# Attention with a ones column for the sums, and the sink columns of a head gathered and multiplied once

## The chip, the cores and the metric

One core of a Trainium2 chip runs the whole program: attention, then two mixture-of-experts layers. The metric is the device time of one execution in microseconds (us), lower is better. Comparisons use the median of several executions; what is read from a profile comes from one execution, and belongs to that execution's own time.

## The reference, cut to what matters

Attention has batch 4, 8 heads, 768 positions, head size 64. Each query sees the first 4 positions (the sinks) and a causal window of 128. Its output feeds the gate and the experts of the next layers, which the change does not touch.

```python
scores = scale * q @ k.T
keep = (pos[None, :] < 4) | ((rel >= 0) & (rel < 128))
scores = np.where(keep, scores, -1e9)
a = np.exp(scores - scores.max(-1, keepdims=True))
a = a / (a.sum(-1, keepdims=True) + 1e-9)
out = a @ v
```

## The kernel before, in words

There are 32 heads, worked through as 16 pairs (`PAIRS`), each pair being heads a = 0 and a = 1. A head has `QB` = 6 query blocks of 128 rows, so a pair has `G` = 12 blocks, g = 0 to 11; i = g % 6 is the block in its head. Each engine has its own loop over pairs and, inside, over g; nothing but semaphores and the order written in these loops sets the order of the work. The last pair is written out, the others are a hardware loop (on VectorE the first is written out too).

A block sees three groups of keys: the previous 128, its own 128, and the 4 sinks, which lie as columns 128 to 131 of a row of 260 scores. For i = 0 there is one group of 128 columns; for i = 1 the sinks are in the previous block already; for i of 2 and more all three count.

For block g the work is:

1. `scores` on TensorE (L730): two fp32r products into one of three PSUM banks. It waits for `qk_split` at the first block of a head, that is, for GpSimd.
2. `mask_scores` on VectorE (L1257): adds the mask and keeps the row maximum, two buffers.
3. `exps` on ScalarE (L1052): exp into one of two `probs` buffers, and through `accum_out` the row sum into a column of `prob_sum[a]`. This is a second instruction, ACTIVATION_READ_ACCUMULATOR, in the trace.
4. `transpose_probs` on TensorE (L741, L743): two transposes of 128 x 128, and for i of 2 and more a third one, of the columns 128 to 255, whose first four are the sinks. Into one of two PSUM banks.
5. `copy_probs` (L1060 on ScalarE for even g, L1264 on VectorE for odd g): from PSUM to `probs_t`, up to 384 columns.
6. `outputs` on TensorE (L755, L757, L758, L760): an fp32 product with 64 columns of V for each group of keys, the third one with `v_sink`, whose rows behind the first four are zero. An fp32 product appears as two instructions in the trace.

TensorE's step g is: transposes of g, scores of g + 3, outputs of g - 1, and at steps 3 and 6 the transposes of x (L770), at 4 and 7 the gate products (L776). VectorE's step g is: mask of g + 2, the copy if g is odd, then `normalize` of the previous pair's head 1 at g = 1 and of head 0 at g = 7. `normalize` adds 1e-9 to the six sums (L1269), drains (L1270), takes reciprocals (L1271), waits for the outputs, for the previous store of x (`x_stored`) and for the transposes of x (`xt_ready`), and multiplies (L1277) the output bank into `x_pair`. ScalarE's step g is: exp of g + 1, the copy if g is even, at steps 4 and 10 the cast of the next pair's K to its high part (L1064, L1065), at 5 and 11 that of Q (L1069). Behind each K cast GpSimd subtracts (`low_qk`, L520, L521, then L526 for Q) to make the low parts that the scores of the next pair need.

SP issues the loads and stores in a fixed order per pair: q and k of head 1 (4 issues, L364 and L365), the store of x of the pair before (L388), V and `v_sink` of head 0 (L368, L369), q and k of head 0, V and `v_sink` of head 1. V's load for head a waits until `pv_done` says that the outputs of that head are complete. A V load is 128 rows of 1536 contiguous bytes.

When the last pair is over, ScalarE writes three tables for the next stage (L1092 to L1094) and copies the last transposes of x (L1096); VectorE adds the last logits (L1327), from which the routing of the first mixture starts. At the beginning GpSimd sets up masks and constants; `consts_ready` (L491) releases the other engines.

Of the kernel before, what the change touches and what calls it, by code (L numbers as in the profile page):

```python
# [13 lines left out]
P = 128  # L14
# [4 lines left out]
def attention_then_two_moes(nc, qT, kT, v, mod_id, mod_bias, wg1, w1a, w2a, wg2_t, w1b, w2b, out):  # L19
# [18 lines left out]
    SB = 3  # L38
    HALF = 65536.0
# [13 lines left out]
    with ctx:  # L53
# [21 lines left out]
        zero = sb("zero", [P, 1])  # L75
        neg_ones = sb("neg_ones", [P, P], BF16)
# [121 lines left out]
        with ExitStack() as early:  # L198
            def sb_early(name, shape, dt=F32):
                return early.enter_context(nc.sbuf_tensor("sb_" + name, shape, dt))  # L200


            q_raw = [sb_early(f"q_raw{a}", [P, S]) for a in range(2)]
            k_raw = [sb_early(f"k_raw{a}", [P, S]) for a in range(2)]


            q_hl = [sb_early(f"q_hl{a}", [P, S], F32R) for a in range(2)]
            kh = [sb_early(f"kh{a}", [P, QB, P + SINK], F32R) for a in range(2)]
            kl = [sb_early(f"kl{a}", [P, QB, P + SINK], F32R) for a in range(2)]
            v_sb = [sb_early(f"v{a}", [P, QB, D]) for a in range(2)]  # L210
# [46 lines left out]
        pv_done = sem("pv_done")  # L257
        normed = sem("normed")
# [101 lines left out]
        def _(sp):  # L360
# [92 lines left out]
        def _(pool):  # L453
# [8 lines left out]
            pool.memset(zero[:], 0.0)  # L462
            pool.iota(col_i[:], pattern=[[1, P]], base=0, channel_multiplier=0)
# [240 lines left out]
        def _(pe):  # L704
# [28 lines left out]
            def transpose_probs(n, g):  # L733
                i = g % QB
                pe.wait_ge(exp_done, n * G + g + 3)

                pe.wait_ge(pt_copied[g % 2], n * QB + g // 2 + 1)
                t = probs_ps[g % 2]
                for c in range(min(i + 1, 2)):
                    at = c * (P + SINK)  # L740
                    mm = pe.transpose(t[:, c * P:(c + 1) * P], probs[g % 2][:, at:at + P], ident[:])  # L741
                if i >= 2:
                    mm = pe.transpose(t[:, 2 * P:3 * P], probs[g % 2][:, P:2 * P], ident[:])  # L743
                mm.then_inc(pt_ready, 1)

            def outputs(n, g):
                a, i = g // QB, g % QB
                if i == 0:
                    pe.wait_ge(v_loaded[a], n * 32 + 32)
# [3 lines left out]
                o = o_ps[a][:, i * D:(i + 1) * D]  # L753
                if i == 0:
                    mm = pe.matmul(o, probs_t[g % 2][:, 0:P], v_sb[a][:, 0], start=True, stop=True)  # L755
                else:
                    pe.matmul(o, probs_t[g % 2][:, 0:P], v_sb[a][:, i - 1], start=True, stop=False)  # L757
                    mm = pe.matmul(o, probs_t[g % 2][:, P:2 * P], v_sb[a][:, i], start=False, stop=i < 2)  # L758
# [21 lines left out]
            def pair(n, last):  # L780
                for g in range(G):
                    transpose_probs(n, g)
                    if not (last and g + SB >= G):
                        scores(n, g + SB)
                    if g >= 1:
                        outputs(n, g - 1)
                    if g in (3, 6):
                        transpose_x(n, g // 3 - 1)
                    if g in (4, 7):
                        gate_x(n, g // 3 - 1)  # L790
                outputs(n, G - 1)
# [4 lines left out]
            with pe.Fori(0, PAIRS - 1) as n:  # L796
                pair(n, False)
            pair(PAIRS - 1, True)
# [241 lines left out]
        def _(act):  # L1040
# [4 lines left out]
            def exps(n, g):  # L1045
                a, i = g // QB % 2, g % QB
# [3 lines left out]
                if i == 0:  # L1050
                    act.wait_ge(normed, n * 2 + g // QB + 1)
                act.activation(probs[g % 2][:, 0:width(g)], masked_scores[g % 2][:, 0:width(g)], ACT.Exp,  # L1052
                               bias=neg_max[g % 2][:], scale=-1.0, accum_out=prob_sum[a][:, i:i + 1]
                               ).then_inc(exp_done, 1)

            def copy_probs(n, g):
                act.wait_ge(pt_ready, n * G + g + 3)
                act.wait_ge(pv_done, n * G + g + 1)
                w = min(g % QB + 1, 3) * P
                act.copy(probs_t[g % 2][:, 0:w], probs_ps[g % 2][:, 0:w]).then_inc(pt_copied[0], 1)  # L1060

# [9 lines left out]
            def pair(n, last):  # L1071
                for g in range(G):
                    if not (last and g + 1 >= G):
                        exps(n, g + 1)
                    if g % 2 == 0:
                        copy_probs(n, g)

# [10 lines left out]
            with act.Fori(0, PAIRS - 1) as n:  # L1088
                pair(n, False)
            pair(PAIRS - 1, True)  # L1090
# [143 lines left out]
        def _(dve):  # L1234
# [25 lines left out]
            def copy_probs(n, g):  # L1260
                dve.wait_ge(pt_ready, n * G + g + 3)
                dve.wait_ge(pv_done, n * G + g + 1)
                w = min(g % QB + 1, 3) * P
                dve.tensor_copy(probs_t[g % 2][:, 0:w], probs_ps[g % 2][:, 0:w]).then_inc(pt_copied[1], 1)  # L1264

            def normalize(n, a):

                dve.wait_ge(exp_done, n * G + (a + 1) * QB + 2)
                dve.tensor_scalar(prob_sum[a][:], prob_sum[a][:], 1e-9, None, ALU.add)  # L1269
                dve.drain()  # L1270
                dve.reciprocal(prob_sum[a][:], prob_sum[a][:])  # L1271
                dve.drain()
                dve.wait_ge(pv_done, n * G + (a + 1) * QB + 2)

                dve.wait_ge(x_stored, n * 16 + 16)
                dve.wait_ge(xt_ready, n * 2 + 3)
                dve.tensor_tensor(x_pair[:, :, a * D:(a + 1) * D],  # L1277
                                  o_ps[a][:, 0:QB * D].rearrange("p (i d) -> p i d", d=D),
# [13 lines left out]
            def pair(n, first, last):  # L1292
                for g in range(G):
# [4 lines left out]
                    if g == 1 and not first:  # L1298
                        normalize(n - 1, 1)
                    if g in (3, 6):  # L1300
                        copy_x(n, g // 3 - 1)
                    if g in (5, 8):
                        add_logits(n, g // 3 - 1)
                    if g == QB + 1:
# [451 lines left out]
```

## Time and profile before

| What | Value |
|---|---|
| median of 3 executions | 1039.8 us (1039.06 to 1044.46) |
| profiled execution, its own time | 1039.01 us |
| its span, first to last instruction | 1037.3 us |
| mean granted TensorE clock | 0.953 |
| TensorE busy (matmul) | 930.9 us, 90% |
| VectorE, ScalarE, GpSimd busy | 58%, 44%, 47% |
| exp, L1052, 192 times | 94.3 us, 491 ns each |
| transposes L741, 352 times | 75.8 us, 290 ns each |

The span is the time between the first and the last instruction; the execution's own time is 1.7 us more. Busy times overlap: a matmul's record includes the latency of the array, so the distance between the starts of successive matmuls, not their length, tells what one costs. The granted clock is given in parts of full speed. Attention takes about the first 280 us, in which the clock is at full speed. Shares are over the whole span unless a window is named.

### The profile page before, as it was taken

To read this page: it belongs to the slowest core of one execution; us is meant where nothing else is said; L and a number is where in the kernel's file an instruction comes from. 1 tells how busy PE (TensorE), PEld (TensorE's weight loads), DVE (VectorE), ACT (ScalarE), POOL (GpSimd) and SP (SyncE) were. 2 spreads that over 40 slices of the span, in tenths; PEclk is the share of its full clock that TensorE was granted. 3 is DMA by queue.
4 is the path that set the end of the run, shared out by engine and by line. 5 is a ranking of instruction groups with operands and counts; after the bars stand their busy time and mean duration, and the time that the engine had idled before them with its cause. 6 is when DMAs were issued, how large, how long until landed. Compare 5 with 4: busy or idle time off the path is not lost.

```text
span 1037.3 us, 21500 instructions
## 1 busy us (share of the span) xinstructions
PE 930.9 (90%) x6490; PEld 804.9 (78%) x6491; DVE 602.6 (58%) x1916; ACT 458.5 (44%) x1012; POOL 491.5 (47%) x454
## 2 busy tenths in 40 slices
PE   4999999999749999999999995338999999999997
PEld 4888989889637888887788884227888888888996
DVE  3767666676665665557555656687555565554210
ACT  4767777677533333335333343013353433533531
POOL 7544454444115222225322226045786966867661
PEclk9999999999959999999999998558999999999999
DMA  8555655555155111115211110052533325434510
GB/s 220 138 144 144 159 144 138 144 139 134 39 195 180 51 41 51 41 41 175 68 41 41 49 43 31 4 193 82 176 141 131 121 102 178 143 127 146 174 46 31
DMA packets 56322, 113.74 MB, mean 110 GB/s; under 512 B 7072, under 2 KB 23584, under 8 KB 56288
## 3 DMA queue, kind: packets, MB, share of 16 engines
q1 hardware_dynamic: 47152, 86.18, 27.9%
q0 software_dynamic: 9136, 27.12, 7.5%
q8 instruction: 20, 0.33, 0.1%
q14 instruction: 14, 0.11, 0.0%
HBM read 93.50 MB, written 19.78 MB: 109 GB/s over the span
## 4 chain that ended last, share of the span: by engine, by line
PE 75%; issue 6%; DVE 5%; POOL 4%; DMA 4%; DVEq 4%; POOLq 1%; ACT 1%; ACTq 0%; SPq 0%
PE ps_bank L1009 5%; PE ps_bank L993 5%; PE ps_bank L863 4%; PE ps_bank L865 4%; PE ps_bank L1011 4%; PE ps_bank L1010 4%; PE ps_bank L864 4%; PE ps_bank L995 4%; PE ps_bank L994 4%; PE ps_bank L845 4%; PE ps_bank L843 4%; PE ps_bank L844 4%; PE ps_bank L741 4%; PE ps_bank L730 3%; PE ps_bank L758 3%
## 5 line engine op out<-in xcount | busy, mean ns | idle before, releaser
L1052 ACT ACTIVATE sb_probs<-sb_masked,sb_neg_max 128x260 f32<-128x260 f32 (+1 forms) x192 | 94.3, 491 | 66.8 <-DVE sb_neg_max L1257 62.1
L520 POOL TENSOR_TENSOR sb_kl<-sb_k_raw,sb_kh 128x768 fp32r<-128x768 f32 x32 | 58.7, 1835 | 121.8 <-ACT sb_kh L1065 121.6
L1483 DVE CUSTOM_DVE_ANT_0 sb_own_products<-ps_bank,sb_wg_rows 128x512 f32<-128x512 f32 x108 | 70.1, 686 | 70.5 <-ACT ps_bank L1131 67.7
L605 POOL TENSOR_TENSOR sb_w2l<-sb_w_raw,sb_w2h 128x1024 fp32r<-128x1024 f32 x44 | 105.2, 2408 | 5.0 <-ACT sb_w2h L1108 2.5
L1257 DVE CUSTOM_DVE_ANT_0 sb_masked<-ps_bank,sb_mask 128x260 f32<-128x260 f32 (+1 forms) x192 | 75.8, 401 | 34.9 <-PE ps_bank L730 31.4
L657 POOL TENSOR_TENSOR sb_w1l<-sb_w_raw,sb_w1h 128x1024 fp32r<-128x1024 f32 x32 | 75.7, 2390 | 42.7 <-ACT sb_w1h L1103 42.5
L993 PE MATMUL ps_bank<-sb_xh,sb_w1h 128*128 128x384 f32 x256 | 91.2, 356 | 0.6 <-DVE sb_xl L1542 0.6
L843 PE MATMUL ps_bank<-sb_w1h,sb_xh 128*128 128x512 f32 x208 | 85.2, 410 | 4.9 <-DVE sb_w1l L1463 3.2
L863 PE MATMUL ps_bank<-sb_w2h,sb_hh 128*128 128x512 f32 x208 | 86.4, 416 | 0.3 <-POOL sb_w2l L605 0.3
L995 PE MATMUL ps_bank<-sb_xh,sb_w1l 128*128 128x384 f32 x256 | 86.4, 338 | 0.0
L994 PE MATMUL ps_bank<-sb_xl,sb_w1h 128*128 128x384 f32 x256 | 86.3, 337 | 0.0
L741 PE MATMUL ps_bank<-sb_ident,sb_probs 128*128 128x128 f32 x352 | 75.8, 290 | 8.1 <-ACT sb_probs L1052 8.1
L845 PE MATMUL ps_bank<-sb_w1h,sb_xl 128*128 128x512 f32 x208 | 82.0, 394 | 0.0
L844 PE MATMUL ps_bank<-sb_w1l,sb_xh 128*128 128x512 f32 x208 | 81.7, 393 | 0.0
L865 PE MATMUL ps_bank<-sb_w2h,sb_hl 128*128 128x512 f32 x208 | 81.5, 392 | 0.0
L864 PE MATMUL ps_bank<-sb_w2l,sb_hh 128*128 128x512 f32 x208 | 81.1, 390 | 0.0
L1009 PE MATMUL ps_bank<-sb_w2h,sb_hh 128*128 128x512 f32 x192 | 80.0, 417 | 0.0
L730 PE MATMUL ps_bank<-sb_kh,sb_q_hl 128*128 128x260 f32 (+1 forms) x192 | 69.6, 363 | 10.9 <-POOL sb_q_hl L526 10.9
L1011 PE MATMUL ps_bank<-sb_w2h,sb_hl 128*128 128x512 f32 x192 | 75.2, 392 | 0.0
L1010 PE MATMUL ps_bank<-sb_w2l,sb_hh 128*128 128x512 f32 x192 | 75.1, 391 | 0.0
L573 POOL DMA_INDIRECT y_logits<-sb_logits_row,sb_put_at x27 | 26.5, 982 | 93.3 <-DMA sb_x_in<-x_rows,sb_gather_at 86.1
L1103 ACT CAST sb_w1h<-sb_w_raw 128x1024 fp32r<-128x1024 f32 x44 | 42.9, 1056 | 59.6 <-DMA sb_w_raw<-w1b 43.3
(306 smaller groups left out, 2525.5 us busy)
## 6 DMA issues: line engine op xcount, KB each, us to landing
sb_w_raw<-w1b SPq DMA_DIRECT2D x8, 2048.0 KB, 8.7
sb_w_raw<-w2b SPq DMA_DIRECT2D x8, 2048.0 KB, 11.2
sb_q_raw<-qT SPq DMA_DIRECT2D x64, 192.0 KB, 3.6
sb_k_raw<-kT SPq DMA_DIRECT2D x64, 192.0 KB, 3.7
sb_v<-v_tiles SPq DMA_DIRECT2D x32, 192.0 KB
x_rows<-sb_x_pair SPq DMA_DIRECT2D x16, 384.0 KB, 3.7
sb_w_raw<-w1a SPq DMA_DIRECT2D x3, 2048.0 KB, 9.1
sb_w_raw<-w2a SPq DMA_DIRECT2D x3, 2048.0 KB, 10.0
```

The source lines that it names most:

```text
L741: mm = pe.transpose(t[:, c * P:(c + 1) * P], probs[g % 2][:, at:at + P], ident[:])
L843: pe.matmul(hp, xh[:, c, 0:P], w1h[:, c, cols], start=(c == 0), stop=False)
L844: pe.matmul(hp, xh[:, c, 0:P], w1l[:, c, cols], start=False, stop=False)
L845: mm = pe.matmul(hp, xl[:, c, 0:P], w1h[:, c, cols], start=False, stop=(c == DC - 1))
L863: pe.matmul(y_ps[:], hh1[:, f], w2h[:, f], start=(f == 0), stop=False)
L864: pe.matmul(y_ps[:], hh1[:, f], w2l[:, f], start=False, stop=False)
L865: mm = pe.matmul(y_ps[:], hl1[:, f], w2h[:, f], start=False, stop=(f == FC - 1))
L993: pe.matmul(hp, w1h[:, c, cols], xh[:, c], start=(c == 0), stop=False)
L994: pe.matmul(hp, w1h[:, c, cols], xl[:, c], start=False, stop=False)
L995: mm = pe.matmul(hp, w1l[:, c, cols], xh[:, c], start=False, stop=(c == DC - 1))
L1009: pe.matmul(yp, hh[:, f, rows], w2h[:, f], start=(f == 0), stop=False)
L1011: mm = pe.matmul(yp, hl[:, f, rows], w2h[:, f], start=False, stop=(f == FC - 1))
```

## The change

The row sums are no longer accumulated by the exp. V gets a 65th column of ones, so each output product gives the sum of its probabilities as a 65th output column; `normalize` reads the six sums from the output bank, writes sum + 1e-9 to PSUM beside them, and takes the reciprocals from there. All six output blocks of a head are one accumulation in a PSUM bank: only the first product of the head has `start=True`, and none but the new last one stops it.

The sinks are treated once per head. `probs` now has a buffer for each of the six blocks. When the exps of a head are done, ScalarE gathers the four sink columns of blocks 2 to 5 into `sink_probs` (128 x 16, `keep_sinks`), TensorE turns them once (`transpose_sinks`, behind the transposes of the next head's first block), ScalarE copies the 16 x 128 result (`copy_sinks`), and one product with 260 columns adds the sink part to the four blocks (`add_sinks`): its other operand, `v_sink`, has for block b the sink values in rows 4b to 4b + 3, and zeros elsewhere, with a ones column of the same pattern (`own_block`). This product stands one step later, at step 7 for head 0, at step 1 of the next pair for head 1; for the last head all of it stands behind the last outputs. The third transpose and the third product of a block are gone, and the copies are 256 columns at most.

So `normalize` moves from step 1 to 2 and from 7 to 8, the transposes of x to steps 4 and 7, the gate products to 5 and 8, the sums of logits to 6 and 9. SP's V load for a head waits for `sinks_added`, writes V in pieces of 256 bytes (64 of each 65 columns), and loads the sink values four times, into the four blocks. GpSimd's setup gets two selections, a drain, and a few small writes. The first pair is now written out on TensorE and ScalarE too.

```diff
-        probs = [sb(f"probs{a}", [P, 2 * P + SINK]) for a in range(2)]
-        v_sink = [sb(f"v_sink{a}", [P, D]) for a in range(2)]
+        sink_t = sb("sink_t", [SB4 * SINK, P])
+        sink_probs = sb("sink_probs", [P, SB4 * SINK])
+        v_sink = [sb(f"v_sink{a}", [SB4 * SINK, SB4, D + 1]) for a in range(2)]
+            v_sb = [sb_early(f"v{a}", [P, QB, D + 1]) for a in range(2)]
+            probs = sb_early("probs", [P, QB, 2 * P + SINK])
...
             def load_v(a, pair):
-                sp.dma_start(v_sb[a][:].rearrange("p t d -> p (t d)"), v[pair * 2 + a]).then_inc(v_loaded[a], 16)
-                sp.dma_start(v_sink[a][0:SINK], v[pair * 2 + a, 0:SINK, 0:D]).then_inc(v_loaded[a], 16)
+                sp.dma_start(v_sb[a][:, :, 0:D], v[pair * 2 + a].rearrange("p (t d) -> p t d", d=D)).then_inc(v_loaded[a], 16)
+                for b in range(SB4):
+                    sp.dma_start(v_sink[a][b * SINK:(b + 1) * SINK, b, 0:D], v[pair * 2 + a, 0:SINK, 0:D]
+                                 ).then_inc(v_loaded[a], 16)
...
-                sp.wait_ge(pv_done, n * G + (a + 1) * QB + 2)
+                sp.wait_ge(sinks_added, n * 2 + a + 1)
                 load_v(a, n + 1)
...
+            pool.affine_select(out=own_block[:], in_=own_block[:], compare_op=ALU.is_ge, fill=0.0, base=0,
+                               pattern=[[-SINK, SB4]], channel_multiplier=1)
+            pool.drain()
+            pool.affine_select(out=own_block[:], in_=own_block[:], compare_op=ALU.is_ge, fill=0.0, base=SINK - 1,
+                               pattern=[[SINK, SB4]], channel_multiplier=-1)
+            for a in range(2):
+                pool.memset(v_sb[a][:, :, D:], 1.0)
+                pool.tensor_copy(v_sink[a][:, :, D], own_block[:])
...
-                if i >= 2:
-                    mm = pe.transpose(t[:, 2 * P:3 * P], probs[g % 2][:, P:2 * P], ident[:])
+                if turn_sinks:
+                    mm = transpose_sinks(n * 2 + g // QB)
                 mm.then_inc(pt_ready, 1)
+            def transpose_sinks(heads):
+                pe.wait_ge(sinks_kept, heads)
+                return pe.transpose(probs_ps[0][0:SB4 * SINK, 2 * P:3 * P], sink_probs[:], ident[:])
+            def add_sinks(n, a):
+                pe.wait_ge(sinks_copied, n * 2 + a + 1)
+                pe.matmul(o_ps[a][:, 2 * (D + 1):QB * (D + 1)], sink_t[:], v_sink[a][:].rearrange("p b d -> p (b d)"),
+                          start=False, stop=True).then_inc(sinks_added, 1)
...
-                if i >= 2:
-                    mm = pe.matmul(o, probs_t[g % 2][:, 2 * P:3 * P], v_sink[a][:], start=False, stop=True)
...
-                if i == 0:
-                    act.wait_ge(normed, n * 2 + g // QB + 1)
-                act.activation(probs[g % 2][:, 0:width(g)], masked_scores[g % 2][:, 0:width(g)], ACT.Exp,
-                               bias=neg_max[g % 2][:], scale=-1.0, accum_out=prob_sum[a][:, i:i + 1]
-                               ).then_inc(exp_done, 1)
+                act.activation(probs[:, g % QB, 0:width(g)], masked_scores[g % 2][:, 0:width(g)], ACT.Exp,
+                               bias=neg_max[g % 2][:], scale=-1.0).then_inc(exp_done, 1)
...
+            def keep_sinks(n, a):
+                act.wait_ge(exp_done, n * G + (a + 1) * QB + 2)
+                act.copy(sink_probs[:].rearrange("p (b s) -> p b s", s=SINK), probs[:, 2:QB, P:P + SINK]).then_inc(sinks_kept, 1)
+            def copy_sinks(n, a):
+                act.wait_ge(pt_ready, n * G + (a + 1) * QB + 3)
+                act.wait_ge(sinks_added, n * 2 + a)
+                act.copy(sink_t[:], probs_ps[0][0:SB4 * SINK, 2 * P:3 * P]).then_inc(sinks_copied, 1)
...
-                dve.wait_ge(exp_done, n * G + (a + 1) * QB + 2)
-                dve.tensor_scalar(prob_sum[a][:], prob_sum[a][:], 1e-9, None, ALU.add)
+                sums = o_ps[a][:, 0:QB * (D + 1)].rearrange("p (i d) -> p i d", d=D + 1)
+                share = o_ps[a][:, QB * (D + 1):QB * (D + 2)]
+                dve.wait_ge(sinks_added, n * 2 + a + 1)
+                dve.tensor_scalar(share, sums[:, :, D], 1e-9, None, ALU.add)
...
```

## Rows read from the trace of the kernel before

**Rows 1.** Windows, six pairs: busy us per engine, granted clock, DMA share, GB/s.

```profile
98.30:196.00 97.70, 93.27 (x794) 87.94 (x794) 67.88 (x240) 69.66 (x218) 46.24 (x37) 1.00 0.57 145
```

**Rows 2.** Chain of waits in one pair: start us, us, what.

```profile
131.57 1.70 DVEq L1270
...
135.85 0.11 PE ps_bank L743
...
136.37 0.22 PE ps_bank L758 x2
```

**Rows 3.** Timeline around that drain: start us, us, engine, line, operation.

```profile
131.42 0.42 DVE L1264 COPY sb_probs_t<-ps_bank 128x256 f32<-128x256 f32 x1
...
131.43 1.82 POOL L526 TENSOR_TENSOR sb_q_hl<-sb_q_raw,sb_q_hl 64x768 fp32r<-64x768 f32 x1 [0.16 <-issue]
...
131.75 1.52 DVE L1269 TENSOR_SCALAR sb_prob_sum<-sb_prob_sum 128x6 f32<-128x6 f32 x1
```

**Rows 4.** Timeline of TensorE in the same pair.

```profile
133.38 0.32 PE L730 MATMUL ps_bank<-sb_kh,sb_q_hl 128*128 128x128 f32 x1 [0.28 <-POOL sb_q_hl L526]
...
134.44 0.55 PE L770 MATMUL ps_bank<-sb_ident,sb_x_pair 128*128 128x128 f32 x3
...
135.42 0.44 PE L741 MATMUL ps_bank<-sb_ident,sb_probs 128*128 128x128 f32 x2 [0.43 <-ACT sb_probs L1052]
```

**Rows 5.** Timeline from T(10) to S(6) of the next pair.

```profile
143.53 0.44 PE L741 MATMUL ps_bank<-sb_ident,sb_probs 128*128 128x128 f32 x2
...
144.49 0.84 ACT L1064 CAST sb_kh<-sb_k_raw 128x768 fp32r<-128x768 f32 x1
...
147.70 1.82 POOL L526 TENSOR_TENSOR sb_q_hl<-sb_q_raw,sb_q_hl 64x768 fp32r<-64x768 f32 x1 [0.16 <-issue]
...
149.65 0.32 PE L730 MATMUL ps_bank<-sb_kh,sb_q_hl 128*128 128x128 f32 x1 [0.28 <-POOL sb_q_hl L526]
```

**Rows 6.** Groups by form, ScalarE, same six pairs: count, busy us, mean ns.

```profile
L1052 ACT ACTIVATION_READ_ACCUMULATOR sb_probs<-sb_masked,sb_neg_max 128x1 f32 x73 | 13.7, 188 | 0.0
...
L1060 ACT COPY sb_probs_t<-ps_bank 128x384 f32<-128x384 f32 x24 | 11.5, 479 | 3.7 <-PE ps_bank L743 2.0
...
L1060 ACT COPY sb_probs_t<-ps_bank 128x128 f32<-128x128 f32 x13 | 3.4, 259 | 0.0
...
L1065 ACT CAST sb_kh<-sb_k_raw 128x24 fp32r<-128x24 f32 x12 | 2.5, 212 | 0.0
```

**Rows 7.** Timeline of SP's queue, two of its issues.

```profile
131.01 0.28 SPq L369 DMA_DIRECT2D sb_v_sink<-v_tiles  x1
...
133.44 0.51 SPq L364 DMA_DIRECT2D sb_q_raw<-qT  x1
```

**Rows 8.** Page, DMA issues: count, KB each, median us to landing.

```profile
x_rows<-sb_x_pair SPq DMA_DIRECT2D x16, 384.0 KB, 3.7
```

**Rows 9.** Busy time in two windows, the first with a store of x.

```profile
135.00:140.00 5.00, 4.58 (x43) 4.59 (x43) 2.70 (x12) 4.46 (x15) 2.44 (x3) 1.00 0.85 224
...
143.00:147.00 4.00, 4.00 (x38) 3.94 (x36) 2.38 (x10) 3.85 (x12) 1.49 (x1) 1.00 0.75 191
```

**Rows 10.** Timeline of the start.

```profile
5.07 0.28 POOL L482 TENSOR_SCALAR_AFFINE_SELECT sb_before<-sb_before 128x128 bf16<-128x128 bf16 x1
...
8.99 1.80 POOL L520 TENSOR_TENSOR sb_kl<-sb_k_raw,sb_kh 128x768 fp32r<-128x768 f32 x1
...
22.71 0.83 ACT L1064 CAST sb_kh<-sb_k_raw 128x768 fp32r<-128x768 f32 x1 [1.74 <-DMA sb_k_raw<-kT]
```

**Rows 11.** Timeline of the end of attention.

```profile
274.35 2.75 ACT L1092 CAST sb_rows_in<-sb_col 128x3072 bf16<-128x3072 f32 x1
...
276.04 0.39 PE L760 MATMUL ps_bank<-sb_v_sink,sb_probs_t 128*128 128x64 f32 x2
...
278.47 0.48 ACT L1096 COPY sb_probs_t<-ps_bank 128x384 f32<-128x384 f32 x1
...
279.87 0.20 DVE L1327 TENSOR_TENSOR sb_logits<-sb_logits,ps_bank 128x48 f32<-128x48 f32 x1 [1.66 <-PE ps_bank L806]
```

More of the change, by code:

```diff
@@ L38, in attention_then_two_moes @@
     SB = 3
+    SB4 = QB - 2
     HALF = 65536.0
@@ L257, in attention_then_two_moes @@
         pv_done = sem("pv_done")
+        sinks_kept = sem("sinks_kept")
+        sinks_copied = sem("sinks_copied")
+        sinks_added = sem("sinks_added")
         normed = sem("normed")
@@ L462, in _ @@
             pool.memset(zero[:], 0.0)
+            pool.memset(own_block[:], 1.0)
             pool.iota(col_i[:], pattern=[[1, P]], base=0, channel_multiplier=0)
@@ L740, in transpose_probs @@
                     at = c * (P + SINK)
[L741 to L743 removed]
+                    mm = pe.transpose(t[:, c * P:(c + 1) * P], probs[:, i, at:at + P], ident[:])
+                if turn_sinks:
+                    mm = transpose_sinks(n * 2 + g // QB)
                 mm.then_inc(pt_ready, 1)
+            def transpose_sinks(heads):
[5 more added lines that the diff above has]
+                          start=False, stop=True).then_inc(sinks_added, 1)
             def outputs(n, g):
@@ L778, in gate_x, with pair @@
                 mm.then_inc(part_logits, 1)
-            def pair(n, last):
+            def pair(n, first, last):
                 for g in range(G):
-                    transpose_probs(n, g)
+                    transpose_probs(n, g, g == QB or g == 0 and not first)
                     if not (last and g + SB >= G):
                         scores(n, g + SB)
+                    if g == 1 and not first:
+                        add_sinks(n - 1, 1)
+                    if g == QB + 1:
+                        add_sinks(n, 0)
                     if g >= 1:
                         outputs(n, g - 1)
-                    if g in (3, 6):
+                    if g in (4, 7):
                         transpose_x(n, g // 3 - 1)
-                    if g in (4, 7):
+                    if g in (5, 8):
                         gate_x(n, g // 3 - 1)
@@ L795, in _ @@
             pe.wait_ge(params_loaded, 16 * (2 + MODS))
-            with pe.Fori(0, PAIRS - 1) as n:
-                pair(n, False)
-            pair(PAIRS - 1, True)
+            pair(0, True, False)
+            with pe.Fori(1, PAIRS - 1) as n:
+                pair(n, False, False)
+            pair(PAIRS - 1, False, True)
+            pe.wait_ge(pt_copied[0], PAIRS * QB + 1)
+            transpose_sinks(PAIRS * 2).then_inc(pt_ready, 1)
+            add_sinks(PAIRS - 1, 1)
             transpose_x(PAIRS, 0)
@@ L1069, in high_q, with pair @@
                 act.copy(q_hl[a][:], q_raw[a][:]).then_inc(q_hi, 1)
-            def pair(n, last):
+            def pair(n, first, last):
                 for g in range(G):
@@ L1074, in pair @@
                         exps(n, g + 1)
+                    if g == QB:
+                        copy_sinks(n, 0)
+                    if g == 0 and not first:
+                        copy_sinks(n - 1, 1)
                     if g % 2 == 0:
                         copy_probs(n, g)
+                    if g in (QB - 1, G - 1):
+                        keep_sinks(n, g // QB)
                     if g in (4, 10) and not last:
@@ L1087, in _ @@
             exps(0, 0)
-            with act.Fori(0, PAIRS - 1) as n:
-                pair(n, False)
-            pair(PAIRS - 1, True)
+            pair(0, True, False)
+            with act.Fori(1, PAIRS - 1) as n:
+                pair(n, False, False)
+            pair(PAIRS - 1, False, True)
+            copy_sinks(PAIRS - 1, 1)
             act.copy(row_of, col[:].unsqueeze(2).to_broadcast([P, P, NT]))
@@ L1297, in pair @@
                         copy_probs(n, g)
-                    if g == 1 and not first:
+                    if g == 2 and not first:
                         normalize(n - 1, 1)
-                    if g in (3, 6):
+                    if g in (4, 7):
                         copy_x(n, g // 3 - 1)
-                    if g in (5, 8):
-                        add_logits(n, g // 3 - 1)
-                    if g == QB + 1:
+                    if g in (6, 9):
+                        add_logits(n, g // 3 - 2)
+                    if g == QB + 2:
                         normalize(n, 0)
```

25 lines of the change are left out of this document (11 added, 14 removed).

## The prediction

> **What bounds the kernel now.** Notation: T(g), S(g), O(g) are TensorE's transposes, scores and outputs of block g of a pair (g = 0 to 11); step g is one turn of its loop. First the busy time of the attention stage: TensorE is busy 95% of it, ScalarE 71%, VectorE 69%, GpSimd 47%, the DMA engines 57%, at a granted clock of 1.00 [rows 1]. So TensorE's work is the first candidate and every fp32 instruction removed from it counts; but 5% of idle says that something else is on the path too. The chain of waits for one pair shows both: a stretch in which VectorE waits 1.70 us at the drain of L1270, and otherwise TensorE instructions laid end to end, one fp32 transpose per 0.11 us and one fp32 output product (two instructions) per 0.22 us [rows 2]. The timeline of one pair shows what that drain is: the 128x6 addition of L1269, SBUF to SBUF, takes 1.52 us and ends at 133.27, just as GpSimd's subtraction, started 0.32 us before it, ends (133.25); the copy ahead of it, which reads PSUM, begins 0.01 us before that subtraction and takes 0.42 us beside it [rows 3]. The idle time on TensorE that follows: its x transposes start at 134.44 and take 0.34 (three by 0.11), T(4) starts at 135.42, 0.64 us later, because exp was late behind the normalization [rows 4].
>
> I cut the period of a pair, 16.27 us (S(6) at 133.38 and at 149.65 [rows 4, 5]), in two stretches. **A**, from T(10) at 143.53 to S(6) of the next pair at 149.65, is 6.12 us and is set by T(10), ScalarE's copy, its cast of K at 144.49, and GpSimd's subtractions, the last from 147.70 to 149.52; TensorE waits at S(6) [rows 5]. **B**, from S(6) to T(10), is 16.27 - 6.12 = 10.15 us and is TensorE's own work plus the 0.64 us.
>
> **The change part by part, in B.** Removed: the third transposes of T(4), T(5), T(8), T(9), 4 x 0.11, and the sink products of O(2) to O(5) and O(8), 5 x 0.22: 1.54 us [rows 2]. Added: one transpose of the gathered sinks at step 6, 0.11, and one product of 260 fp32 columns at step 7. No row has so wide an fp32 product. From below, it is no cheaper than two of the 64-column kind's instructions, 0.22 us; from above, if time goes with columns, 0.22 x 260/64 = 0.90. A transpose streams 128 columns in 0.11, so by columns 260 in one instruction take 0.22 and the two take 0.45 [rows 2]; I take 0.45 since 128 is the nearest width. The Trainium skill (FP8 and Floating Point Precision, TensorE Precision Notes) says true fp32 takes four passes; as an estimate from that, 4 x 260 columns at 2.4 GHz are 0.43 us, and the sum would be the same. The two new semaphore waits of TensorE cost together about 0.1, as the step from a transpose to the next product does where nobody is late. The 65th column of each output is within 0.22 x 1/64, nothing.
>
> **The drain.** The new addition reads and writes PSUM, the reciprocal reads PSUM. The PSUM copy that ran beside GpSimd's subtraction was not held up [rows 3], so I take 0.64 as gone, with 0 as the other end. The same comes out by the Trainium skill (VectorE: DVE Perf Modes, Why PSUM operands drop a tier): the two-port mode needs SBUF at both ends, so this addition would no longer compete for the port that GpSimd holds. What is late next in its place: with normalization one block later, mask(5) is queued behind it, and T(5) needs it a whole step afterwards; that covers about 1.2 us. B becomes 10.15 - 1.54 - 0.64 + 0.11 + 0.45 + 0.1 = 8.63 us.
>
> **In A.** TensorE sheds 4 x 0.11 + 3 x 0.22 = 1.10 and gains 0.56, but it waits for GpSimd at S(6) anyway, so this is hidden, the 260-column product of head 1 (step 1) too. The chain itself gets shorter by one transpose (0.11) and by the narrower copy: 384 columns take 0.48 and 128 take 0.26 [rows 6], so 256 take about 0.37, 0.11 less. Gathering the sinks (16 columns; a 24-column cast takes 0.21) comes behind the K cast in ScalarE's queue, and the removed accumulator reads, 0.19 for each exp, pay for it [rows 6]. Against this, at step 8 VectorE does mask(10), the two small operations, the multiplication, then mask(11), and exp(11) stands ahead of that copy on ScalarE: I work out that the copy is about 0.2 late. A is 6.12 - 0.22 + 0.2 = 6.1. Period 14.73; gain 1.54 per pair, 15 times: 23.1. The last pair, with no GpSimd work, gains B's 1.5 and, behind T(10), 2 x 0.11 + 3 x 0.22 - 0.11 = 0.8. Together 25.4 us.
>
> **SP's queue and DMA.** A V load goes from 1 + 1 to 1 + 4 issues; one sink issue takes 0.28, with its gap about 0.38, so SP is 1.15 us longer at it per head [rows 7]. V(n,1) now waits for the product at step 1 of the next pair, ahead of the loads of q/k head 1 and of the store of x. The q/k loads are needed some 3 us after they land, V(n,1) at step 7, some 2 us after; the store is the close one. Counted from T(0): the product ends at about 2.3, five V issues take 2.0, four q/k issues 2.5 (0.51 each and a gap [rows 7]), the store's own set-up 0.5: issued at 7.3 to 7.4, landed 3.7 later [rows 8], at 11.1. The multiplication of head 0 at step 8 (T(8) at 9.4 and 1.7 of VectorE's queue) wants it at 11.1 too. I count it as just covered. Transfer time: in a window that holds only the four q/k loads of a head (191 GB/s x 4 us = 0.76 MB) the DMA engines are busy 0.75 x 4 = 3.0 us, and in one with the store besides 0.85 x 5 = 4.25, so the store's 768 pieces of 512 B cost about 1.3 us [rows 9]. V becomes 768 pieces of 256 B per head: between its share by bytes (a quarter of 3.0, about 0.7) and the store's 1.3. Nothing waits for either. Total DMA share goes from 57% to about 70%. The Trainium skill (DMA: Bandwidth & Descriptors, Specifications) speaks against the change here: line rate needs at least 512 B, below that the engine reads, modifies and writes; doubling the 1.3 gives 2.6 us per head, still under the free time. No row of before has a large transfer of such pieces.
>
> **Start.** GpSimd's own setup runs right up to its first subtraction at 8.99, which the first score waits for. Two more selections at 0.28 each, overlapped to about 0.25 [rows 10], their drain, a memset and four tiny writes: about 1.1 us, on the path. SP's six more V issues (2.3 us) stand ahead of the parameters, the gate rows and the q/k loads of pair 1, for which ScalarE already waited 1.74 us at 22.71 [rows 10]. That queue is filled with 2 MB of gate rows, so part of the 2.3 is hidden: I take 1.2, between 0 and 2.3. Start: 2.3.
>
> **End.** Behind the last O(11), which starts at 276.04, come now the transpose, ScalarE's copy, the product, and only then normalization. ScalarE's copies of the tables began at 274.35 and its copy of x at 278.47, 4.12 us later; VectorE's last sum of logits at 279.87 is 1.40 behind that [rows 11]. Now the tables stand behind the sink copy, which starts 0.4 us and is over 0.6 us after O(11) ends (276.26). So the logits come at 276.26 + 0.63 + 4.12 + 1.40 = 282.4 instead of 279.87: 2.5 us lost, and normalization itself (about 2 us later) hides under it. From there on all is as before.
>
> Sum: 25.4 - 2.3 - 2.5 = 20.6. The profiled execution took 1039.01 for a span of 1037.3; 1018.4 by it. The median of the runs shown, 1039.8, is 0.8 above it: 1019.2, so **1019**.
>
> **Rivals.** (1) The store of x is late. The multiplication of head 0 waits for it, VectorE stands, mask(11) and exp(11) wait and with them ScalarE's copy, K cast and GpSimd. For it: my slack is zero. Against: nothing ever waited on it before, and the loads ahead of it are short. At 0.7 us per pair it gives back 11: 1030. (2) The addition still waits for GpSimd: about 1.0 us at step 2, of which 0.6 reach T(5): 9 us, 1028. Against: the copy in rows 3. (3) More gain: if GpSimd's chain does not limit A and the product is at its lower end, A is 5.0, B is 8.4: 1.3 us more per pair, about 1000; half of that, 1009. Against: TensorE's wait at S(6) in each pair. (4) Slower than before: V in 256 B pieces makes DMA the bound. Now the engines are busy 0.57 x 16.27 = 9.3 us per pair, 1.4 of it V; 7.9 + 2c reaches 16.3 at c = 4.2 us per head, three times the store's price. At c = 5 the period is 17.9, 1.6 longer than before for 15 pairs, with start and end 4.8: about 1068; at c = 4.5 about 1053. It decides from c = 4.2. (5) The gain is lost in waits that I do not see, as three engines hand each block on in 1.2 us and two stand above 69%: about 1038.
>
> **How the numbers follow.** My forecast 0.50 (own range 1011 to 1028), rival 1 0.20 (1027 to 1036), rival 2 0.05, rival 3 0.10 (1000 to 1011), rival 4 0.07, rival 5 0.08. A change of 0.5%, 5 us, is what can be told from none. Faster: 0.50 + 0.17 + 0.05 + 0.10 = 0.82; same 0.03 + 0.08 = 0.11; slower 0.07. The range 1008 to 1036 leaves out rival 4, half of 5 and half of 3, some 0.16.
>
> **What would show it.** The addition at 0.2 us or less in all 32 cases, and no 1.70 us drain; S(6) still waiting for GpSimd; a period near 14.7; a product of about 0.45 us; the multiplication at step 8 not waiting for SP's store; the logits of the end 6.2 us behind the last O(11); the first subtraction at about 10.1. It is wrong if T(1) to T(11) wait for ScalarE's exp by more than 0.5 us in a pair, if the DMA share passes 0.9, or if the period does not change.

## The result, and the profile after

| | before | after |
|---|---|---|
| median of the runs timed in turn on one chip | 1042.59 (1038.65 to 1046.91) | 1036.93 (1032.15 to 1040.10) |
| ratio | | 0.9946, 95% interval 0.9930 to 0.9963 |
| the profiled execution's own time | 1039.01 | 1038.64 |
| its span | 1037.3 | 1036.9 |
| store of x of the first pair issued at | 38.87 | 51.43 |
| store of x of the last pair issued at | 277.05 | 273.74 |
| last sum of logits | 279.87 | 278.09 |

The kernel became faster by 0.54%, about 5.7 us. The forecast was 1019 us, 20.6 us less than the 1039.01 and 1039.8 that it started from, with a range of 1008 to 1036. The direction was right, the size was not: 1036.93 lies above the range.

The profiled executions differ by only 0.4 us, so they don't show the 5.7 us of the medians: the one before is among the shortest of its kernel (1038.65 to 1046.91), the one after lies above the median of its own. They show where a gain of this size is made and lost. Between the first and the last store of x, 15 periods, the changed kernel takes 222.31 us and the one before 238.18: 15.87 gained. Ahead of the first store 12.56 are lost, behind the last store 1.53 up to the logits and about 1.4 in all that follows. 15.87 - 12.56 - 1.53 - 1.4 = 0.4.

The clock lines of the two pages first (slices of 1/40 of the span, digits in tenths), before and after, then the packets after:

```profile
PEclk9999999999959999999999998558999999999999
```

```profile
PEclk9599999999759999999999998557999999999999
...
DMA packets 77570, 113.84 MB, mean 110 GB/s; under 512 B 32416, under 2 KB 44832, under 8 KB 77536
```

The second digit of the clock line, 5 where before it was 9, is the main finding. The loads in small pieces are as predicted: 32416 packets under 512 B instead of 7072. Now the steady pairs. A window over seven of them (length, then busy us and instructions of PE, PEld, DVE, ACT and POOL, granted clock, DMA share, GB/s):

```profile
99.49:204.81 105.32, 101.93 (x800) 90.47 (x800) 67.71 (x281) 74.41 (x197) 53.57 (x42) 1.00 0.64 157
```

Against [rows 1], TensorE is busy 97% instead of 95%, the DMA share is 0.64 instead of 0.57, and a pair takes 105.32 / 7 = 15.05 us instead of 97.70 / 6 = 16.28.

The chain of waits of the changed kernel through TensorE's middle stretch (start, length, what) goes from one TensorE instruction to the next:

```profile
127.95 0.77 PE ps_bank L803 x6
128.72 0.16 PE ps_bank L759
128.88 0.11 PE ps_bank L767
128.99 0.24 PE ps_bank L748 x2
129.24 0.17 PE ps_bank L786 x2
129.41 0.22 PE ps_bank L787 x2
...
130.09 0.63 PE ps_bank L772 x2
```

The drain of L1270 in [rows 2] is gone, the transpose of the sinks costs 0.11, the product of 260 columns 0.63. S(6) starts at 125.03 and T(10) at 133.64: stretch B takes 8.61 us, predicted 8.63. Around the end of B stands a wait that was not there before (timeline of step 8: start, length, engine, operation, and in brackets the idle time ahead of it with what ended it):

```profile
132.28 0.17 DVE L1321 TENSOR_SCALAR ps_bank<-ps_bank 128x6 f32<-128x6 f32 x1
...
133.44 0.56 DVE L1327 TENSOR_TENSOR sb_x_pair<-ps_bank,sb_prob_sum 128x384 f32<-128x384 f32 x1 [0.71 <-DMA x_rows<-sb_x_pair]
...
134.72 0.44 PE L786 MATMUL ps_bank<-sb_v,sb_probs_t 128*128 128x65 f32 x2 [0.46 <-DVE sb_probs_t L1314]
```

The addition takes 0.17 us instead of 1.52 [rows 3]. But the multiplication waits 0.71 us for the store of x; VectorE's mask and copy stand behind it, and TensorE idles 0.46 for that copy. This idle time lies behind T(10), so stretch A pays for it: the next S(6) starts at 140.17, and A is 6.53. The waits view from 40 to 250 us (in total, times, longest) says that this is the rule:

```profile
DVE sb_x_pair L1327 <- DMA x_rows<-sb_x_pair: 7.1, 12, 0.7
```

Then the start. TensorE's timeline, and the loads on SP's queue:

```profile
23.98 0.80 PE L803 MATMUL ps_bank<-sb_wg,sb_x_pair_t 128*128 128x8 f32 x6
29.30 0.47 PE L759 MATMUL ps_bank<-sb_ident,sb_probs 128*128 128x128 f32 x1 [4.52 <-ACT sb_probs L1084]
...
13.53 4.05 SPq L390 DMA_DIRECT2D sb_wg_rows<-wg_t  x8
17.63 0.54 SPq L371 DMA_DIRECT2D sb_q_raw<-qT  x1
```

The loads of q and k of pair 1 stand behind the eight loads of gate rows and are issued from 17.63 on, 3.7 us later than before (13.93). ScalarE's cast of K waits 5.4 us for them, not 1.74 [rows 10]:

```profile
ACT sb_kh L1106 <- DMA sb_k_raw<-kT: 5.4, 1, 5.4
```

That cast stands in ScalarE's queue ahead of an exp. So TensorE, which had been busy nearly without a gap, idles 4.52 us (before: 0.93), and this is what its granted clock does (the last three columns are the clock, the DMA share and GB/s):

```profile
20.00:25.00 5.00, 4.78 (x34) 4.68 (x33) 2.00 (x9) 0.88 (x2) 2.02 (x6) 1.00 1.06 304
25.00:30.00 5.00, 0.70 (x3) 0.63 (x4) 0.19 (x1) 2.00 (x6) 0.97 (x1) 0.92 0.93 202
30.00:35.00 5.00, 5.00 (x21) 4.10 (x21) 1.71 (x8) 1.80 (x7) 2.85 (x3) 0.50 0.07 17
...
45.00:50.00 5.00, 5.00 (x23) 4.33 (x23) 2.42 (x10) 1.39 (x4) 0.00 (x0) 0.50 0.26 51
50.00:55.00 5.00, 5.00 (x35) 4.98 (x35) 2.05 (x8) 3.45 (x10) 3.38 (x3) 0.69 0.91 226
55.00:60.00 5.00, 5.00 (x41) 4.35 (x40) 3.37 (x16) 2.46 (x7) 0.46 (x1) 1.00 0.20 45
```

In 25 to 30 TensorE does 0.70 us of work. From 30 to 50, in the two windows left out as in those shown, though busy 5.00 of each 5 us, it runs at 0.50, the lower of its two levels (1.2 instead of 2.4 GHz), with 21 to 27 matmuls in 5 us where it does 37 to 46 at 1.00 (55 to 75 us). The kernel before, in the windows from 20 to 30:

```profile
20.00:25.00 5.00, 4.07 (x38) 3.93 (x36) 2.23 (x9) 2.77 (x7) 2.65 (x5) 1.00 0.99 218
25.00:30.00 5.00, 4.51 (x40) 4.24 (x40) 4.08 (x14) 2.90 (x11) 2.56 (x3) 1.00 0.33 90
```

So a wait that is 3.7 us longer goes with a first store that is 12.6 us late: the rest is a stretch of over 20 us at half speed. Its end falls behind the first store, and the next store is another 3.1 us late (18.14 us behind the first, where the later pairs take 15.02).

### The profile page after: what moved, and what is told of

It is laid out like the page before. It is cut to its first block, busy times and chain, and to the rows that moved or that the text cites. A ratio compares the mean times of both kernels' runs of the same rounds, so it can differ in the third digit from the quotient of the medians.

```text
span 1036.9 us, 20971 instructions
## 1 busy us (share of the span) xinstructions
PE 929.5 (90%) x6202; PEld 791.7 (76%) x6203; DVE 577.2 (56%) x1916; ACT 443.4 (43%) x884; POOL 492.2 (47%) x461
## 2 busy tenths in 40 slices
DMA packets 77570, 113.84 MB, mean 110 GB/s; under 512 B 32416, under 2 KB 44832, under 8 KB 77536
## 4 chain that ended last, share of the span: by engine, by line
PE 69%; DMA 7%; issue 6%; DVE 5%; POOL 4%; ACT 3%; SPq 3%; POOLq 2%; DVEq 1%; ACTq 0%
PE ps_bank L1028 5%; PE ps_bank L1044 5%; PE ps_bank L1046 4%; PE ps_bank L898 4%; PE ps_bank L900 4%; PE ps_bank L1045 4%; PE ps_bank L899 4%; PE ps_bank L1030 4%; PE ps_bank L1029 4%; PE ps_bank L880 4%; PE ps_bank L878 4%; PE ps_bank L879 4%; PE ps_bank L759 3%; PE ps_bank L930 2%; PE ps_bank L748 2%
## 5 line engine op out<-in xcount | busy, mean ns | idle before, releaser
L748 PE MATMUL ps_bank<-sb_kh,sb_q_hl 128*128 128x260 f32 (+1 forms) x192 | 72.4, 377 | 6.5 <-POOL sb_q_hl L544 6.5
```

## The experiments

Each ratio is against the kernel before, timed in turn on the same chip. Of each profile the issue times of the store of x are read: the first, and the period as a mean over eleven pairs in the middle (before: 38.87 and 16.26; after: 51.43 and 15.02).

### The gate rows behind the loads of pair 1

In the changed kernel SP issues q and k of pair 1, both heads, ahead of the eight broadcasts of gate rows:

```diff
-            for e in range(E):
-                sp.dma_start(wg2_rows[:, e], wg2_t[e:e + 1].to_broadcast([P, DM])).then_inc(wg2_loaded, 16)
...
             load_next_qk(0, 0)
-            load_beside(0, True, False)
+            load_next_qk(0, 1)
+            for e in range(E):
+                sp.dma_start(wg2_rows[:, e], wg2_t[e:e + 1].to_broadcast([P, DM])).then_inc(wg2_loaded, 16)
+            load_beside(0, True, False, False)
```

> The changed kernel, with SP issuing the q/k loads of pair 1 ahead of the eight broadcasts of gate rows (2 MB). Theory A (the lost gain went at the start: the q/k loads stand behind six more V issues and the 2 MB, ScalarE waits 5.4 us for K, TensorE idles 4.5 us and its granted clock is at half from about 30 to 52 us): the wait and the half clock both go, about 11 us faster than the changed kernel, near 1026. Theory B (the start costs only its wait and something else, as the steady period, eats the gain): 3 to 4 us faster, 1033, and the half clock stays.

Measured: 1024.46 us, ratio 0.9839 (0.9813 to 0.9864), against 0.9946 for the changed kernel: 1.07%, 11 us. First store at 39.69 instead of 51.43, period 15.04. The granted clock of the same stretch:

```profile
20.00:25.00 5.00, 5.00 (x40) 4.98 (x39) 2.40 (x10) 3.37 (x9) 3.59 (x7) 1.00 1.00 252
25.00:30.00 5.00, 5.00 (x43) 4.43 (x41) 3.36 (x14) 2.46 (x7) 2.28 (x3) 1.00 1.04 333
30.00:35.00 5.00, 4.67 (x36) 3.94 (x35) 3.23 (x16) 4.20 (x13) 3.52 (x3) 1.00 0.68 169
```

No pause of TensorE longer than 0.33 us, no fall of the clock, 36 to 43 matmuls in 5 us. The lost 11 us of the medians are the wait for K at the start and what the clock does behind it. (In the profiled executions it is more, 11.7 at the first store and 3.1 behind it; the changed kernel's profile lies above its median.) The waits for the store stay (7.9 us, 14 times).

The same edit in the kernel before:

> The same reordering of SP in the kernel before, as a control. Theory A: here K was waited for by 1.7 us and TensorE idled under 1 us at full clock, so it gains 1 to 2 us, ratio 0.998 to 0.999. If the gain were that of the order in itself and not of the change, it would be 10 us here too.

Measured: 1038.62 us, ratio 0.9961 (0.9945 to 0.9977): some 4 us, more than expected. Its executions lie within 1037.76 to 1040.45, those of the kernel before in 8 us. I take it that some executions of the kernel before lose clock at this place too. The mean clock of whole executions fits: of the 17 beside this run, the eight up to 1041.73 us had 0.945 to 0.953, the nine from 1043.96 on 0.938 to 0.945. Its own profile, 1039.01 us, shows a clock of 1.00 up to 60 us, so for that very kernel this stays an inference; two neighbours of it below show the fall.

### Six more issues in the kernel before

The other way round: nothing of the change but its price at SP. Behind the first two V loads three 1 KB loads are added each, to a buffer that nobody reads.

```diff
                 load_v(a, 0)
+                for b in range(3):
+                    sp.dma_start(extra_sink[b * SINK:(b + 1) * SINK, a], v[a, 0:SINK, 0:D]).then_inc(extra_loaded, 16)
```

> The kernel before, with six more loads of 1 KB (sink values of V, into a buffer of their own that nobody reads) behind its first V loads, as many issues as the change adds there. Theory A1 (issues of SP ahead of the q/k loads are what delays K): K is waited for by 3 to 4 us instead of 1.7, TensorE's idle time grows to 3 us, the clock falls to half, and the kernel is 5 to 10 us slower than before. Theory A2 (the V load in pieces of 256 B fills the DMA engines): no change within 1 us.

The profiled execution, 1048.38 us:

```profile
20.00:25.00 5.00, 2.98 (x28) 2.84 (x26) 1.76 (x7) 0.48 (x1) 1.33 (x4) 0.96 1.06 253
25.00:30.00 5.00, 2.94 (x15) 2.94 (x15) 0.61 (x3) 3.22 (x10) 3.15 (x3) 0.50 0.49 109
30.00:35.00 5.00, 5.00 (x26) 5.00 (x26) 3.02 (x13) 1.78 (x6) 0.68 (x1) 0.50 0.74 189
...
ACT sb_kh L1069 <- DMA sb_k_raw<-kT: 5.9, 2, 4.9
```

Six small loads make K wait 4.9 us and bring the half clock into the old kernel; its first store comes at 46.16, 7.3 us late. The mechanism is shown without any other part of the change, and V in pieces of 256 bytes isn't needed for it. The loads of q and k are issued 1.9 us later than before (15.82), the cast of K starts 3.0 later (25.67); in the changed kernel it was 3.7 and 5.3. So K came late by more than the issues, and why the transfers took longer no run shows. Over all executions the loss is less than the 5 to 10 us expected: 1045.62, ratio 1.0023 (1.0002 to 1.0044), some 2.4 us, in a spread of 5 us. What a given execution loses here varies, in the kernel before too.

### The store of x ahead of the loads

On top of the gate rows' new place:

```diff
             def load_beside(n, first, last, qk1=True):
-                if qk1:
-                    load_next_qk(n, 1)
                 if not first:
                     store_x(n - 1)
+                if qk1:
+                    load_next_qk(n, 1)
```

> The kernel of e1, and the store of x issued before the q/k loads of head 1 rather than after them. Theory C (the store lands too late for the multiplication of head 0: VectorE waits 0.7 us for it and TensorE 0.46 us for the copy behind it, in each pair): 14 times 0.4 to 0.5 us, 6 to 7 us below e1, and no wait on x_rows. Theory D (the wait is covered elsewhere, GpSimd's chain to S(6) sets the period): under 2 us below e1.

Measured: 1018.47 us, ratio 0.9780 (0.9753 to 0.9807). The waits for the store are gone, and the period is 14.65; S(6) stands at 123.52 and T(10) at 132.12, so B is 8.60 and A 6.05, predicted 8.63 and 6.1. Rival 1 is true, at 0.39 us per pair instead of 0.7. In the window of seven pairs TensorE is busy 99%:

```profile
95.98:198.60 102.62, 101.76 (x800) 90.50 (x799) 67.72 (x280) 74.42 (x197) 53.60 (x42) 1.00 0.68 162
```

Timed once more, beside the two versions with earlier casts below:

> The kernel of e3 once more, beside e9 and e10 on the same chip, so that they can be compared. Expected ratio 0.978 again, within 0.003.

1018.74 us, ratio 0.9781 (0.9762 to 0.9800).

### The addition alone

In the kernel before, the addition of 1e-9 and the drain behind it are left out, so this part is not computed:

```diff
-                dve.tensor_scalar(prob_sum[a][:], prob_sum[a][:], 1e-9, None, ALU.add)
-                dve.drain()
                 dve.reciprocal(prob_sum[a][:], prob_sum[a][:])
```

> The kernel before without the addition of 1e-9 to the sums and the drain behind it (that part of the computation is left out). It asks what the stalled addition was worth alone. Theory E (0.64 us of TensorE's idle time per pair come from it): 9 to 10 us faster than before, ratio 0.991. Theory F (the reciprocal, SBUF to SBUF as well, is held up in the same way): the stall only moves to it, under 1 us.

Measured: 1030.92 us, ratio 0.9887 (0.9859 to 0.9915); period 15.36, so 0.9 us per pair, not 0.64. This one instruction and its drain are worth more than half of the 1.61 per pair that the version with the store first gains. The gain is that large although this profile has the trouble of the start in a small form (the clock is 0.69 in the next window):

```profile
20.00:25.00 5.00, 3.72 (x35) 3.58 (x33) 1.86 (x8) 1.72 (x6) 1.36 (x5) 1.00 1.04 226
25.00:30.00 5.00, 4.68 (x27) 4.68 (x28) 2.81 (x11) 2.76 (x10) 3.79 (x3) 0.62 0.24 62
```

SP's order is that of the kernel before here, and the loads of q and k are issued only 0.27 us later (14.20); yet the cast of K starts at 23.93, not at 22.71, and TensorE idles 1.60, not 0.93. So the landing of K differs by a microsecond between executions of one order, and with it whether the clock falls.

With the gate rows moved as well:

> The kernel before with both of its own faults mended: gate rows behind the q/k loads, and the addition of 1e-9 with its drain left out (that part is not computed). It asks what the removed TensorE work is worth when stall and start are taken out of both sides: compare with e3. Periods of a pair seen so far: 15.36 us without the addition, 14.65 in e3, so theory A says about 15 x 0.7 = 10 us above e3 less what e3 loses at the end, near 1026. If sinks and sums brought nothing and only the stall did, it equals e3, 1018 to 1020.

1024.69 us, ratio 0.9847 (0.9815 to 0.9880). Two small edits of the kernel before, without any sink gathering, give what the whole change gives with the same gate rows (0.9839). The changed kernel has the shorter period there too, 15.04 against 15.36, but that is 0.32 x 15 = 4.8 us, and its longer end takes most of it (see below). With the store in place as well the work taken off TensorE shows: 0.9780, 0.7% or some 7 us; the period is 14.65 against 15.36, 0.71 x 15 = 10.7, less the end.

### What bounds it then

Three edits of the version with both mends. First, the cast of Q is done one step later, so that exp comes ahead of it on ScalarE:

> The kernel of e3 with ScalarE's cast of Q moved behind the next exp and copies (from steps 5 and 11 to steps 6 and 0). Theory G (at the pair's end, T(1) waits for ScalarE, whose queue holds K cast, exp, gathering, Q cast, exp; the Q cast is 0.7 us that GpSimd does not need yet): T(1) no longer waits, period 14.65 down by 0.4 to 0.7, 6 to 10 us below e3. Theory H (GpSimd's chain to S(6) takes over at once): under 2 us.

1022.30 us, ratio 0.9813 (0.9790 to 0.9835), so it isn't faster, and by the two ratios some 3.5 us slower than the version without this edit. The period is 14.92 instead of 14.65. GpSimd's subtraction of Q follows the cast, and now TensorE waits for it at S(6):

```profile
PE ps_bank L750 <- POOL sb_q_hl L546: 3.7, 14, 0.3
```

Both casts one step earlier:

> The kernel of e3 with both of ScalarE's casts one step earlier (K from steps 4 and 10 to 3 and 9, Q from 5 and 11 to 4 and 10). The run with the later Q cast was slower than e3, with TensorE waiting for GpSimd at S(6); e3 waits for ScalarE at T(1). Theory J (the two chains out of ScalarE's queue tie, one through the casts to GpSimd's split, one through exp to T(1), and both get room from an earlier K cast): period 14.65 down to about 14.2, 6 us below e3. Theory K (with the casts earlier other exps come late, or the q/k loads are not there yet): as e3 or slower.

1019.77 us, ratio 0.9798 (0.9775 to 0.9822): no difference from 0.9781 that could be told. K isn't there so early:

```profile
ACT sb_kh L1108 <- DMA sb_k_raw<-kT: 12.6, 14, 1.2
```

So the casts are placed where two chains meet, ScalarE's queue to T(1) and GpSimd's to S(6); which of them is the longer by a little isn't settled.

The product of the sinks cut from 260 to 65 columns, with the sinks of blocks 3 to 5 left out:

```diff
-                pe.matmul(o_ps[a][:, 2 * (D + 1):QB * (D + 1)], sink_t[:], v_sink[a][:].rearrange("p b d -> p (b d)"),
+                pe.matmul(o_ps[a][:, 2 * (D + 1):3 * (D + 1)], sink_t[:], v_sink[a][:, 0],
```

> The kernel of e3 with the sink product narrowed from 260 to 65 columns, so the sinks of blocks 3 to 5 are left out of the output. The 260-column product takes 0.63 us of TensorE, a 65-column one 0.22. Theory I (TensorE is the path around step 7 and hidden at step 1): 0.4 per pair for one of the two, 6 us below e3. If both are on the path 12 us; if other engines set the pace throughout, 0.

1015.94 us, ratio 0.9747 (0.9719 to 0.9774). TensorE's groups in the middle pairs (busy, mean ns of one), first with 260 columns, then with 65:

```profile
L774 PE MATMUL ps_bank<-sb_v_sink,sb_sink_t 16*128 16x260 f32 x28 | 9.8, 430 | 0.0
```

```profile
L774 PE MATMUL ps_bank<-sb_v_sink,sb_sink_t 16*128 16x65 f32 x28 | 6.0, 295 | 0.0
```

A product, two instructions, is shorter by 2 x 0.135 = 0.27, and from its start to the next instruction's it takes 0.36 instead of 0.63. The period is shorter by 0.27 too (14.37), though a pair has two products: B is 8.34 instead of 8.60, A stays at 6.05. So the one at step 7 counts, the one at step 1 is hidden in A, as the prediction had it.

### The parameters ahead of V

At the start TensorE also waits 0.86 us for the gate's parameters. With the casts earlier, these loads were put ahead of the first V loads:

> The kernel of e9, and SP loads the parameters ahead of the first V loads. T(0) waits 0.86 us for the bias in all kernels with the change, behind the ten V issues. Expected: that wait gone, 0.8 to 1 us below e9; if V becomes what is waited for instead, no change.

1024.15 us, ratio 0.9852 (0.9810 to 0.9895), some 5 us slower than without, where 0.8 to 1 less was expected. V with its sinks became the load that is late:

```profile
PE ps_bank L786 <- DMA sb_v_sink<-v_tiles: 3.7, 1, 3.7
```

TensorE idles again, and its granted clock in the windows 30 to 40 is 0.80 and 0.52. A third load at another place, and the same course.

## Why the prediction was wrong, by its steps

- **Start, 2.3 us: this step failed.** The first store is 12.6 us late. Both parts were named (1.1 of setup and 2.3 of issues). The setup was right: the first subtraction starts at 9.96, forecast 10.1. The loads of pair 1 were issued 3.7 us later, the full sum and a little more, and K's cast started 5.3 later; half of the issues was taken as hidden behind the gate rows, and none was. More than that, the step ended with the wait. It did not ask what the pause does to TensorE's clock, though [rows 10] already had K late by 1.74. Putting the gate rows behind those loads gives back 11 us.
- **The store of x, "just covered": failed, at 0.39 us per pair.** The slack was worked out as zero and 0.20 given to rival 1. The store's wait is 0.7 where it occurs, of which TensorE gets 0.4: 0.39 x 14 is 5.5, and the version with the store first is 6.0 us faster by the medians and 4.0 by the profiled executions.
- **B, 8.63 us: measured 8.61.** That it comes so close is luck in part, as two of its terms are off and cancel. The product costs 0.63 on TensorE's chain, not 0.45. The estimate worked out from the Trainium skill (FP8 and Floating Point Precision, TensorE Precision Notes), four passes, gave 0.43 and is short too. From 65 to 260 columns it grows by 0.27; as an estimate, 260 columns at that rate are 0.36 of the 0.63, and the rest does not grow with the columns. Against the 0.18 too little stand the 0.1 counted for the two waits, of which the chain above shows nothing, and a gap of 0.13 ahead of the x transposes at 134.44 [rows 4], which is gone (the product before them starts at 134.09 and counts 0.22). The outputs that are left take 0.17 and 0.22 as before.
- **The drain, 0.64 per pair: right in kind, too small.** It is gone, and the experiment without the addition gives 0.9. The addition in PSUM takes 0.17 in all 32 cases. At 132.28, in the row shown with the result, GpSimd is idle beside it; in 14 of the others, those of the previous pair's head 1, it runs 0.7 us into a subtraction, as here:

```profile
138.23 1.81 POOL L544 TENSOR_TENSOR sb_q_hl<-sb_q_raw,sb_q_hl 64x768 fp32r<-64x768 f32 x1 [0.16 <-issue]
...
138.92 0.17 DVE L1321 TENSOR_SCALAR ps_bank<-ps_bank 128x6 f32<-128x6 f32 x1
```

  The Trainium skill (VectorE: DVE Perf Modes, Why PSUM operands drop a tier) says that an operand in PSUM keeps VectorE out of the mode that takes both SBUF read ports; the trace agrees with 0.17 against 1.52.
- **A, 6.1 us: the size was right, the reason wrong.** It is 6.05 without the store's wait and 6.53 with it. It was said that TensorE waits for GpSimd at S(6). In the changed kernel the chain goes from the mask through ScalarE's casts and exp to T(1) and reaches S(6) with TensorE busy:

```profile
135.78 0.21 ACT sb_kh L1107
135.98 0.30 ACT sb_probs L1084
...
136.38 0.73 ACT sb_q_hl L1111
137.11 0.42 ACT sb_probs L1084
...
137.58 0.44 PE ps_bank L759 x2
```

- **The period, 14.73: measured 15.02, and 14.65 with the store first.** The gain over 15 periods is 15.9, not 23.1. 7.2 lack: the store's wait is 0.39 x 14 = 5.5 of it and the first interval, which holds the end of the half clock, 3.1; some 1.1 come back, as 14.65 is below 14.73.
- **End, 2.5 us lost: 3.7.** The last O(11) ends at 270.8, the logits follow 7.3 us behind, not 6.2; before it was 3.6. ScalarE's copy of x was forecast 4.75 behind that end and starts 4.57 behind it (275.37). The term that was too small is the one behind the copy: 1.40 was taken from the kernel before, and it is 2.72. TensorE's granted clock falls here too, and the six gate products take 1.45 instead of 0.84:

```profile
270.00:275.00 5.00, 3.30 (x15) 2.10 (x14) 1.45 (x5) 3.92 (x4) 0.00 (x0) 0.65 0.06 17
275.00:280.00 5.00, 3.04 (x14) 2.64 (x12) 1.88 (x6) 0.83 (x2) 0.00 (x0) 0.50 0.20 61
...
271.39 1.14 PE L772 MATMUL ps_bank<-sb_v_sink,sb_sink_t 16*128 16x260 f32 x2 [0.34 <-ACT sb_sink_t L1102]
...
273.77 0.90 PE L797 MATMUL ps_bank<-sb_ident,sb_x_pair 128*128 128x128 f32 x3 [1.24 <-DVE sb_x_pair L1327]
...
275.32 1.45 PE L803 MATMUL ps_bank<-sb_wg,sb_x_pair_t 128*128 128x8 f32 x6
```

- **DMA, a share of some 0.70: 0.64.** The 256 B pieces don't bound anything. Rival 4 did not happen.

The sum of the steady state was nearly right; with both mends the kernel takes 1018.5 us, where 1019 was forecast for the change as it stood. That they meet is luck in part: the period is shorter than forecast and the end longer, and the gate rows' new place is worth some 4 us in the kernel before too, which no term of the forecast held. It doesn't save the forecast: it had the order of SP's queue in view twice, at the start and at the store, and took it as harmless twice.

Open: how often an execution of the kernel before loses clock at the start (its spread, the mean clock of its longer executions, and the 4 us from moving its gate rows speak for it; its own profile doesn't show it). The 1.4 us by which the part behind the logits differs between the two profiles need no cause of their own: in profiles of kernels that are alike there, this part takes 757.04 to 758.68 us without the gathered sinks, and with them 757.69 to 763.68. The longest is that of the second timing of the version with the store first, which had its logits at 258.42, as the first had (258.39), and took 1023.89 us against 1018.45.

## What to carry to other kernels

Whoever adds a few small loads to a queue should go through what is queued behind them, up to the first load that somebody already waits for: here that wait grew by the full time of the issues and more. And a new pause of TensorE is to be priced with the clock behind it, not by its own length; look at the granted clock in windows around each pause. Large transfers that are needed late (here the gate rows) belong behind the small ones that are needed next, and a store that frees a buffer ahead of loads that have slack.

## What was not expected of the hardware

- After 4.52 us of idle time TensorE's granted clock went to 0.50 and stayed there for 20 us and more while TensorE was busy in every window. In the experiment without the addition, 0.62 and 0.69 in two windows followed a pause of 1.60 us; the kernel before had a pause of 0.93, with 4.07 and 4.51 us busy in the windows from 20 to 30, and kept 1.00.
- An fp32 product of 16 rows and 260 columns takes 0.63 us from its start to the next instruction's, one of 65 columns 0.36.
- An addition of 128x6 takes 0.17 us in PSUM, also within a subtraction of GpSimd. In SBUF, in the kernel before, it ended with the subtraction: in the middle pairs it took 1.50 to 1.52 where it began 0.32 to 0.35 into one of 1.82, 0.23 to 0.25 where it began 1.6 into it, and 0.16 in the last pair, where none ran. The reciprocal of the same size, SBUF to SBUF, took 0.18 in all 32 cases of the experiment without the addition, although it began within such a subtraction in 30 of them:

```profile
129.97 0.18 DVE L1269 RECIPROCAL sb_prob_sum<-sb_prob_sum 128x6 f32<-128x6 f32 x1
...
129.64 1.82 POOL L526 TENSOR_TENSOR sb_q_hl<-sb_q_raw,sb_q_hl 64x768 fp32r<-64x768 f32 x1 [0.16 <-issue]
```
